# One transpose copy given to VectorE and half a matrix product moved forward at the seam between attention and MLP

## The edit

In step 71, the last one with scores, VectorE instead of ScalarE copies the first of the two transposes (pair 68), between its maxima and its masks. In step 72, the first half of tile 0's product of the first MLP goes ahead of the step's value products. It waits for 143 masks, no longer for all 144; the second half, in step 73, keeps its place and waits for all 144.

```diff
@@ scalar
                 if 0 <= old < TILES:
-                    transposed(old // 2, 0)
+                    if v != DOUBLES - 1:
+                        transposed(old // 2, 0)
                     transposed(old // 2, 1)
@@ vector
+            def transposed_first_half(d):
+
+                dve.wait_ge(t_made, 2 * d + 2)
+                dve.wait_ge(o_made, d // 3 - 1)
+                col = prob_col(2 * d)
+                heads = slice(col // GC, col // GC + 2)
+                out = p_sb[:, 0:KT, :].rearrange("p k (x c) -> p x k c", c=GC)[:, heads, :, col % GC:col % GC + DH]
+                nc.vector.tensor_copy(out, t_ps[0][:, :].rearrange("p (x k c) -> p x k c", x=2, k=KT)
+                                      ).then_inc(p_made, 1)
+
...
                     if group != GROUPS - 2:
                         invert(group)
+                if u == DOUBLES - 1:
+
+                    transposed_first_half((2 * u - LAG_T) // 2)
                 if u < DOUBLES:
                     keep(a)
                     keep(b)
@@ tensor
+                if v == DOUBLES:
+
+                    pe.wait_ge(kept_made, TILES - 1)
+                    pe.wait_ge(xlo_made, 1)
+                    hidden(0, 0, (0,))
                 if 0 <= six < SIXES:
                     values(six, chunk)
-                if DOUBLES <= v < DOUBLES + 2:
-
+                if v == DOUBLES + 1:
                     pe.wait_ge(kept_made, TILES)
-                    pe.wait_ge(xlo_made, 1)
-                    hidden(0, 0, (v - DOUBLES,))
+                    hidden(0, 0, (1,))
```

## The computation

```python
def _attn_ref(q, k, v, tau):           # q, k, v: 4 x 8 heads x 576 x 64
    scores = scale * np.matmul(q, k.transpose(0, 1, 3, 2))
    thresh = np.max(scores, axis=-1, keepdims=True) - tau
    scores = np.where(scores >= thresh, scores, -1000000000.0)
    scores = scores - np.max(scores, axis=-1, keepdims=True)
    attn = np.exp(scores)
    attn = attn / (np.sum(attn, axis=-1, keepdims=True) + 1e-09)
    return np.matmul(attn, v)

def _moe_ref(x, w_in, w_out, g_ln):    # x: 2304 x 512, w_in: 512 x 1024
    h = x @ w_in
    h_max = np.max(h, axis=-1, keepdims=True)
    e = np.exp(h - h_max)
    solu = h * (e / (np.sum(e, axis=-1, keepdims=True) + 1e-09))
    mu = np.mean(solu, axis=-1, keepdims=True)
    var = np.mean((solu - mu) ** 2, axis=-1, keepdims=True)
    return ((solu - mu) / np.sqrt(var + 1e-06) * g_ln) @ w_out

def _moe2_ref(x, w_in, w_out):         # w_in: 512 x 2048
    h = x @ w_in
    return (np.maximum(h, 0.0) + np.log1p(np.exp(-np.abs(h)))) @ w_out
...
x = attn_out.transpose(0, 2, 1, 3).reshape(B * S, H * D)
return _moe2_ref(_moe_ref(x, ...), ...)
```

## The kernel as it stood

| | before |
|---|---|
| median of 3 runs | 864.54 us |
| the profiled execution's own time | 863.58 us |
| its span | 861.8 us |
| granted TensorE clock | 1.0 of full speed |
| TensorE busy | 850.1 us (99%) |
| VectorE busy | 664.9 us (77%) |
| ScalarE busy | 586.9 us (68%) |
| GpSimd busy | 405.6 us (47%) |
| chain that ended last: TensorE, VectorE, issue, GpSimd, ScalarE | 91%, 4%, 2%, 1%, 1% |

### One profiled run, no edit

The page is one execution under the profiler, slowest core; times in us unless marked ns, Lnnn a source line. Parts: engine busy times, 40 slices in busy tenths (PEclk is TensorE's granted clock), DMA queues, the critical chain, the costliest instruction groups (busy, mean ns, idle before and its releaser), DMA issues.

```text
span 861.8 us, 17224 instructions
## 1 busy us (share of the span) xinstructions
PE 850.1 (99%) x6353; PEld 714.9 (83%) x6353; DVE 664.9 (77%) x1273; ACT 586.9 (68%) x1092; POOL 405.6 (47%) x544
## 2 busy tenths in 40 slices
PE   7999999999999999999999999999999999999998
PEld 4666676676677988989899999999999999999996
DVE  7999999999936885646673978668768767767975
ACT  4888998888876655545674766676666667666664
POOL 4666888667626867536521333333333333333331
PEclk9999999999999999999999999999999999999999
DMA  6813441343001210000035101001000000000001
GB/s 167 229 38 83 104 104 38 84 111 127 2 2 50 69 55 1 1 2 1 1 98 181 41 1 38 1 1 38 0 1 24 14 1 1 37 0 1 37 0 37
DMA packets 30814, 39.16 MB, mean 45 GB/s; under 512 B 4752, under 2 KB 18448, under 8 KB 30736
## 3 DMA queue, kind: packets, MB, share of 16 engines
q1 hardware_dynamic: 30352, 37.99, 15.8%
q10 hardware_dynamic: 384, 0.16, 0.1%
HBM read 33.43 MB, written 4.72 MB: 44 GB/s over the span
## 4 chain that ended last, share of the span: by engine, by line
PE 91%; DVE 4%; issue 2%; POOL 1%; ACT 1%; DMA 0%; SPq 0%; DVEq 0%; ACTq 0%
PE m_ps L1512 23%; PE f_ps L1654 23%; PE y_all L1535 12%; PE s_ps L1418 8%; PE o_ps L1464 8%; PE h_ps L1562 7%; PE h_ps L1389 4%; PE t_ps L1434 3%; DVE ntop L1108 2%; DVE kept L1118 1%; PE s_ps L1413 1%; PE lt_ps L1549 1%; POOL thresh L566 1%; POOL w_lo L550 1%; PE l_ps L1429 0%
## 5 line engine op out<-in xcount | busy, mean ns | idle before, releaser
L688 POOL TENSOR_TENSOR w_lo<-w_rest,w_hi 128x512 fp32r<-128x512 f32 x82 | 109.4, 1334 | 246.2 <-ACT w_hi L871 246.2
L1512 PE MATMUL m_ps<-y_hi,w 128*128 128x384 f32 x768 | 211.8, 337 | 0.0
L1512 PEld LDWEIGHTS m_ps<-y_hi,w 128*128 128x128 f32 x768 | 140.3, 188 | 3.9
L748 ACT ACTIVATE expd<-s_ps,ntop 128x576 f32<-128x576 f32 x144 | 106.3, 742 | 38.7 <-DVE ntop L1108 36.8
L1512 PE MATMUL m_ps<-y_lo,w 128*128 128x384 f32 x384 | 129.0, 336 | 0.0
L871 ACT CAST w_hi<-w_rest 128x512 fp32r<-128x512 f32 x82 | 51.0, 622 | 107.0 <-PE f_ps L1654 103.7
L1316 DVE SCALAR_TENSOR_TENSOR g<-u,z 128x384 f32<-128x384 f32 x96 | 53.6, 559 | 80.8 <-ACT u L887 80.8
L1118 DVE SCALAR_TENSOR_TENSOR kept<-s_ps,thresh,expd 128x576 f32<-128x576 f32 x144 | 112.7, 815 | 2.9 <-POOL thresh L566 0.6
L1108 DVE TENSOR_REDUCE ntop<-s_ps 128x1 f32<-128x576 f32 x144 | 107.4, 757 | 7.1
L1654 PE MATMUL f_ps<-w_hi,g_lo 128*128 128x512 f32 x282 | 111.5, 395 | 0.0
L1654 PE MATMUL f_ps<-w_hi,g_hi 128*128 128x512 f32 x282 | 110.8, 393 | 0.0
(11 more groups left out here) (156 smaller groups left out, 1750.6 us busy)
## 6 DMA issues: line engine op xcount, KB each, us to landing
q_sb<-q_t SPq DMA_DIRECT2D x28, 288.0 KB, 5.0
v_sb<-v_main SPq DMA_DIRECT2D x16, 256.0 KB, 3.1
stage<-w_in SPq DMA_DIRECT2D x8, 512.0 KB, 5.3
stage<-w_in SPq DMA_DIRECT2D x16, 256.0 KB, 3.5
out<-o_sb SPq DMA_DIRECT2D x5, 768.0 KB, 3.5
w_rest<-w_out SPq DMA_DIRECT2D x7, 512.0 KB, 5.7
k_sb<-k_t SPq DMA_DIRECT2D x21, 144.0 KB, 4.7
stage<-w_out SPq DMA_DIRECT2D x4, 512.0 KB, 6.4
```

What stands on the lines that cost most here:

```text
L688: nc.gpsimd.tensor_tensor(w4[1][n % 2], w4_rows(n % F2, 1)[:, 0, :], f32(w4[0][n % 2]), ALU.subtract).then_inc(w4lo_made, 1)
L748: nc.scalar.activation(expd[:, tile % 2, :].rearrange("p (a b) -> p a b", a=2), s_ps[tile % 2][:, :, 0:HALF], ACT.Exp, bias=ntop[:, tile % ...
L1512: last = nc.tensor.matmul(m_ps[n % 4][:, 0:GC], w[n % F2][:, k, :], y[odd][:, k, :], start=(k == 0 and m == 0), stop=(k == C - 1 and m == 2))
```

## Timing with the edit

About level: a run takes 0.18% less time than it did.

| | before | after |
|---|---|---|
| median of 13 runs each | 864.41 us | 862.09 us |
| the profiled execution's own time | 863.58 us | 861.63 us |
| its span | 861.8 us | 859.9 us |
| TensorE busy | 850.1 us | 849.8 us |
| VectorE busy | 664.9 us | 667.3 us |

The ratio of after to before is 0.9982 (95% interval 0.9975 to 0.9989): 1.6 us less of 864.4, between 0.95 and 2.2.

The account below looks back on a forecast made before the run. The prediction took TensorE to bound the kernel: two waits won, 0.53 + 0.24 = 0.77 us, less about 0.1 us for semaphores and a matmul switch, gave 0.65 us. It forecast 863.9 us, range 863.3 to 864.7.

Parts of the forecast that it names:

- TensorE's wait for ScalarE's queue before the transposes would go, 0.53 us: End of attention: with one copy off ScalarE, the transposes start near 239.94 instead of 240.47, 0.53 us won.
- The wait before the value products would be filled by the matrix product, 0.24 us: After the transposes, the MLP half starts at once and the output's copy is ready when it ends: 0.24 us won.
- VectorE's copy would take about 0.68 us and hardly delay the masks: Between VectorE's maxima and masks: the copy takes 0.68 us, ends at 239.79 and delays the next mask about 0.07 us.
- the feared way to slower: VectorE's scattered copy takes three times 0.68 us, so the MLP half starts 1.25 us later than summed: 865.1 us.
- A tenth of a microsecond off for semaphores and switches between kinds of matmul: About 0.1 us taken off the 0.77 us sum for semaphores and a switch between kinds of matmul.
- Behind the seam TensorE would have nothing to lose it to: After the end of attention TensorE has no wait to lose the 0.65 us to, so it should reach the end.
- Only the seam would change: The forecast sum held only the two waits at the end of attention and the 0.1 us deduction: 0.65 us.

## Afterwards

### Why the prediction was wrong: the seam was right, the end was left out

The measured outcome has two causes of nearly the same size. TensorE lost two waits at the seam between attention and MLP, 0.82 us in the trace. And the last output store landed 0.70 us earlier: with ScalarE's program two instructions shorter, an instruction fetch no longer fell among the last stores. Together they are 1.5 us of 864, a ratio of 0.9982; the measured one is 0.9982 (0.9975 to 0.9989). The forecast had the first alone, at 0.65 us, and so 863.9 us in a range from 863.3 to 864.7, where 862.09 us were measured. With the end added it would have been 863.2 us, just below that range; most of what is still missing, about 0.9 us, is a difference in the first 14 us of the program that each execution draws anew, told below.

**TensorE's wait for ScalarE's queue before the transposes would go, 0.53 us: right.** With the copy given to VectorE alone, the stretch of TensorE from the transposes of step 71, the last step with scores, to those of step 73 took 7.14 us instead of 7.65, 0.51 less. The wait itself was 0.49 us in the profile, so the 0.53 was already a little more than its row gave.

**The wait before the value products would be filled by the matrix product, 0.24 us: right, a little small.** With the whole change the matrix product started at 240.29 us, right behind the transposes, and the value products behind it waited for nothing. With the product moved alone the stretch took 7.33 us, 0.32 less. With both halves it took 6.83, 0.82 less. The two gains add up, since they close different waits: with the copy alone the value products still waited 0.23 us for ScalarE's copy of the attention output, which had moved forward together with the transposes.

**VectorE's copy would take about 0.68 us and hardly delay the masks: right.** It took 0.68 us, from 238.63 to 239.31, and the mask behind it started at 239.32; counted from the transposes of step 71 that is 1.58 us, where it was 1.59 before. So the feared way to slower, a scattered copy of three times 0.68 us, did not come about.

**A tenth of a microsecond off for semaphores and switches between kinds of matmul: wrong, but small.** No run shows such a cost; the sum without it was 0.77 us, the trace shows 0.82.

**Behind the seam TensorE would have nothing to lose it to: right.** From step 73 to VectorE's last copy it is 612.09 us before and 612.10 us after.

**Only the seam would change: this is the step that failed.** The sum held the seam alone and put everything outside it, the end of the program above all, at nothing without a reason. From the last copy to the end of the span it is 3.93 us before and 3.23 us after. Before, an instruction packet was moved between 858.5 and 859.0 us, in the midst of the last stores, and these then had a tail of 2 KB packets at 12 to 35 GB/s in all, as if one DMA engine were behind the others. After, the stores ended without such a tail, and the instruction packet came over 1.5 us after their end. That this comes with the length of ScalarE's program and not with the seam is shown three ways. One operation moved from ScalarE to VectorE at a place where nothing waits for it left the seam at 7.64 us and gave the early end (3.24 us), with a ratio of 0.9990 (0.9981 to 0.9999). The matrix product moved alone left ScalarE's program as it was and kept the late end (4.1 us) and nearly the whole time (0.9998). And the whole change with ScalarE's program filled up again to its length of before, by two small copies in idle time, kept the seam's gain (6.84 us) and had the late end back (3.9 us): 0.9992 (0.9983 to 1.0001). With VectorE's program brought back to its length of before instead, by two memsets less, the end stayed early (3.2 us), at 0.9978 (0.9969 to 0.9987). What stays open is how the fetch holds up the store: the two came and went together in all ten traces, but no trace names the DMA engine of a packet.

The Trainium skill, in the section on queues, rings and completion order of "DMA: Bandwidth & Descriptors", says that a DMA engine takes turns between the queue rows that have work for it, and that row 14 holds refills of the runtime. The trace agrees as far as it goes: the fetch is listed as q14 instruction, and the packets of q1 that came late, six in half a microsecond, are as few as one engine moves; that it is the engine of the fetch isn't shown. The skill's "Runtime: NRT & Kernel Launch", in the section on instruction fetch mechanics, says that the programs are streamed in by the sequencer's own DMA queue and that crossing from one block to the next is mostly hidden. Here one fetch was not hidden: with it among the last stores the last one landed 0.7 us later.

The medians differ by 2.3 us, more than seam and end explain, and the rest is chance. The runs of both kernels fall into two groups about a microsecond apart: before, three runs at 863.40 to 863.79 us and ten at 864.26 to 864.70; after, seven at 861.63 to 862.09 and six at 862.72 to 863.31. Lower group against lower and upper against upper, their medians differ by 1.6 and 1.5 us, which is what seam and end give. But the median before lies in the upper group and the one after in the lower, and the three runs from which the forecast was counted were all in the upper one. A second comparison of the same two kernels gave 863.67 and 862.46 us, 1.2 us apart, at a ratio of 0.9984 (0.9975 to 0.9993). One trace pair alone can mislead too: of its 1.9 us, 0.35 us was a load at the start that happened to land earlier (first maximum at 5.78 us against 6.13), while a second trace of the changed program had it at 5.60 and traces of five variants of it at 5.40 to 6.15.

### What to carry to other kernels

When an edit moves a wait of a saturated engine, compare landmarks ahead of the place, behind it and at the last instruction, and then look at what lies between the last instruction and the end of the span: here nearly half of the gain was there (0.70 of 1.52 us). Look at the start as well, and at single runs before medians: where they fall into groups, compare group with group. For a forecast under 0.2%, allow for a shift of that kind in the range whenever the edit changes the length of an engine's program, and test it with an operation that moves where nobody waits for it. Two waits on the same queue can be separate: here moving the queue forward took the first (0.51 us), and only other work filled the second (0.32 us).

### What the runs showed of the hardware

With an instruction packet of 8 KB (33 of them in 0.27 MB on q14) among the last stores, the last one landed 0.6 to 0.9 us later than without: so in all three programs in which ScalarE's was 1567 instructions long as compiled, and in none of the seven traces with 1565 or 1566. The fetch itself took 0.67 us before (8.3% of 16 engines in half a microsecond), and 0.30 us (3.8%) with the matrix product moved alone, while the stores came as late; why the shorter one costs as much is open.

The time from the first maximum to step 71 was 231.95 to 232.12 us in six traces and 232.67 to 233.05 us in four. The changed program itself had 231.96 us once and 233.05 once, so the code alone does not set it, and the spread is larger than the seam's whole gain. The difference lies in the first 14 us. TensorE's timeline in the first trace of the changed program, and then in its second:

```profile
5.80 0.76 PE L1432 MATMUL s_ps<-k_sb,q_sb 64*128 64x288 f32 x4 [0.65 <-DVE q_sb L1096]
6.49 0.99 PE L1487 MATMUL o_ps<-ident 128*128 128x128 f32 x7
...
13.08 1.09 PE L1487 MATMUL o_ps<-ident 128*128 128x128 f32 x8
```

```profile
4.23 2.70 PE L1432 MATMUL s_ps<-k_sb,q_sb 64*128 64x288 f32 x8
6.86 1.76 PE L1487 MATMUL o_ps<-ident 128*128 128x128 f32 x7
...
13.96 1.09 PE L1487 MATMUL o_ps<-ident 128*128 128x128 f32 x8
```

Up to about 10 us the same matmuls took nearly twice as long in the second: 0.34 us for one of the scores instead of 0.19, 0.25 instead of 0.14 for one that only keeps TensorE busy. Later they took the same, and the two traces stay apart by what they had lost or won by then. The record of the granted clock fits this: in the six traces its first stretch, at full speed, begins at 4.3 to 6.2 us, in the four at 10.0 to 10.5 us. The page's mean clock, 1.0 in both, hides it, since nothing is recorded ahead of that stretch. The four traced executions with the late start took a time of the upper group of the runs of their kernel, the six others one of the lower, as far as the groups can be told apart. What decides between an early and a late start is open: TensorE had done the same twelve matmuls ahead of it in both traces, from 1.42 us on for 2.82 us.
